# Low-part products of the down projection moved one up projection later, on one core

## The chip, the cores and the metric

The kernel runs on one core of a Trainium2 chip. The time is the device time of one execution in microseconds (us); of the kernel before there are three runs beside one profiled execution.

## What is computed

A causal convolution of 7 taps (weights from a softmax) over x (4 x 4096 x 192), then two layers on the 16384 rows, each an up projection to 2048, a nonlinearity, and a down projection back to 192:

```python
x = attn_out.reshape(B * S, D)
h = np.maximum(x @ w_in, 0.0);  x = h * h @ w_out            # layer 1
h = x @ w_in2;  g = np.where(h > 0.0, h, np.exp(np.minimum(h, 0.0)) - 1.0)
out = g @ w_out2                                             # layer 2
```

## The kernel before

Every fp32 product is made of three products of fp32r parts: high by high, high by low and low by high. The tokens go in 32 tiles of 512 columns. A tile's layer is a *half*: half 2b is layer 2 of tile b-1, half 2b+1 is layer 1 of tile b+1 (the first two halves, and the last two, are of one layer). A half has 16 steps of 128 rows of the 2048, in 8 *pairs* q = 0..7; in the text pairs are numbered through, so that pair 8 is the first of half 1.

For each pair n TensorE (PE) does three things. **up(n)**: 18 matmuls of 64 rows and 512 columns into two of the four banks `bank_h` (L303). **hi(n)**, the part of `down_project` at L356: 12 matmuls that read `act_hi`, into `bank_a` (outputs 0 to 127) and `bank_b` (the last 64 outputs, and products of low weights). **lo(n)**, at L378: 8 matmuls that read `act_lo`. The loops are written out by hand: up(n+1), hi(n), lo(n), and so on; each engine's program is its own list of instructions, kept in step by semaphores.

Between up(n) and hi(n), in layer 1, ScalarE (ACT) does two relus, two squares into `act_hi` (L473) and two squares into `act32` (L478); in layer 2 it does two exponentials, VectorE (DVE) makes `act32` (L620, L622), and ACT casts it to `act_hi` (L489). DVE then subtracts, `act_lo = act32 - act_hi` (`lo_part`, L614, two per pair). At the end of each half ACT copies one bank (`copy_a`, `copy_b`) and DVE adds the other (`add_a`, `add_b`), ACT moves the upper rows (`copy_b_lo`) and DVE adds them. ACT runs these copies between its two `act_hi` of the next half's first pair.

`reuse` lets ACT overwrite `act_hi`, and with it the rest of the pair's buffers, once the pair before last has been read by PE (`down_done`). DVE also computes the next tile's convolution: 14 instructions `tap` (L558, L561), in the first tile two or three per pair in pairs 0 to 5. ACT rounds the two convolution sums (`hi_x`), and waits for them in its own list; DVE subtracts them (`lo_x`), and SP then issues the transfer `swap_mov`, loads of weights, and the next x. In the first 72 us GpSimd (POOL) splits the weights of both layers (L259 to L281).

Of the kernel before, what the change touches and what calls it, by code (L numbers as in the profile page):

```python
# [14 lines left out]
def bass_conv_mlp_mlp_kernel(nc, x, weight, w_in1, w_out1, w_in2, w_out2, out):  # L15
# [8 lines left out]
    LAST = TILES - 1  # L24
# [17 lines left out]
    with ctx:  # L42
# [6 lines left out]
        def sem(name):  # L49
            return ctx.enter_context(nc.semaphore(name))  # L50
# [79 lines left out]
        elu_done = sem("elu_done")  # L130
        hi_ready = sem("hi_ready")
        lo_ready = sem("lo_ready")
        down_done = sem("down_done")
        part_a_done = sem("part_a_done")
        part_b_done = sem("part_b_done")
        a_done = sem("a_done")
# [11 lines left out]
        def pairs_before(b, h):  # L148
            return PAIRS * (2 * b + h)
# [136 lines left out]
        @block.tensor  # L286
        def _(pe):
            def up(b, kind, h, q):

                m, half = kind[h], 2 * b + h  # L290
                if q == 0:
                    pe.wait_ge(mov_lo_done, 2 * half)
                    pe.wait_ge(mov_swapped, 32 * half)
                    if m == 1:
                        pe.wait_ge(mov_doubled, 16 * (b + h))
                if kind == FIRST and h == 0 and q % CP == 0:
                    pe.wait_ge(w1_up_done[q // CP], 1)
                cols = slice(q * P, (q + 1) * P)
                products = [(mov, i, part, weights) for i, mov in ((0, mov_a), (2, mov_b), (1, mov_s))
                            for weights, part in ((up_hi, 0), (up_hi, 1), (up_lo, 0))]  # L300
                for n, (mov, i, part, weights) in enumerate(products):
                    for t, rows in enumerate(ROWS):
                        done = pe.matmul(bank_h[2 * (q % 2) + t][:, :], weights[m][rows, i, cols],  # L303
                                         mov[h][rows, part, :], start=n == 0, stop=n == len(products) - 1)
                done.then_inc(h_ready, 1)

            def first_ups():

                def product(q, weights, mov, i, part, start=False, stop=False):
                    for t, rows in enumerate(ROWS):  # L310
                        done = pe.matmul(bank_h[2 * q + t][:, :], weights[0][rows, i, q * P:(q + 1) * P],
                                         mov[0][rows, part, :], start=start, stop=stop)
                    return done

                pe.wait_ge(w1_up_hi_done, 1)

                for n in range(WARM):
                    for t, rows in enumerate(ROWS):
                        pe.matmul(bank_h[2 + t][:, 0:2 * P], up_hi[0][rows, 0, 0:P], up_hi[0][rows, 1, 0:2 * P],
                                  start=True, stop=True)  # L320
                pe.wait_ge(x0_b_lo_done, 2)
                pe.wait_ge(x0_b_doubled, 32)
                for q in range(2):
                    product(q, up_hi, mov_b, 2, 0, start=True)
                    product(q, up_hi, mov_b, 2, 1)
                pe.wait_ge(x0_a_hi_done, 1)
                for q in range(2):
                    product(q, up_hi, mov_a, 0, 0)
                pe.wait_ge(w1_up_done[0], 1)
                for q in range(2):  # L330
                    product(q, up_lo, mov_b, 2, 0)
                    product(q, up_lo, mov_a, 0, 0)
                pe.wait_ge(x0_s_hi_done, 2)
                pe.wait_ge(x0_a_lo_done, 1)
                for q in range(2):
                    product(q, up_hi, mov_a, 0, 1)
                    product(q, up_hi, mov_s, 1, 0)
                    product(q, up_lo, mov_s, 1, 0)
                pe.wait_ge(x0_s_lo_done, 2)
                for q in range(2):  # L340
                    product(q, up_hi, mov_s, 1, 1, stop=True).then_inc(h_ready, 1)

            def down_project(b, kind, h, q):
                half, before = 2 * b + h, STEPS * (2 * b + h) + 2 * q
                first, last = q == 0, q == PAIRS - 1

                used = first and not (kind == FIRST and h == 0)
                if used:
                    pe.wait_ge(a_done, half)
                if kind == FIRST and h == 0 and q % CP == 0:  # L350
                    pe.wait_ge(w1_down_done[q // CP], 1 if first else 2)
                def hi_products(t, columns, banks):
                    f, s = q + PAIRS * t, 2 * (q % 2) + t
                    for n, cols in enumerate(columns):
                        for rows, bank in zip(ROWS, banks):
                            pe.matmul(bank[:, :], down[kind[h]][rows, f, cols], act_hi[s][rows, :],  # L356
                                      start=first and t == 0 and n == 0, stop=False)

                pe.wait_ge(hi_ready, before + 1)
                hi_products(0, (HI_A, LO_A), bank_a)  # L360
                if not first:
                    hi_products(0, (HI_LO_B,), bank_b)
                pe.wait_ge(hi_ready, before + 2)
                hi_products(1, (HI_A, LO_A), bank_a)
                if used:
                    pe.wait_ge(halves_b_done, half)
                if first and kind == FIRST and h == 0:
                    pe.wait_ge(w1_down_done[0], 2)
                if first:
                    hi_products(0, (HI_LO_B,), bank_b)  # L370
                hi_products(1, (HI_LO_B,), bank_b)
                for t in range(2):
                    f, s = q + PAIRS * t, 2 * (q % 2) + t
                    w, lo, stop = down[kind[h]], act_lo[s], last and t == 1
                    pe.wait_ge(lo_ready, before + t + 1)
                    for cols, banks in ((HI_A, bank_a), (HI_LO_B, bank_b)):
                        for rows, bank in zip(ROWS, banks):
                            done = pe.matmul(bank[:, :], w[rows, f, cols], lo[rows, :], start=False, stop=stop)  # L378
                done.then_inc(down_done, 1)

            def steps(b, kind):
                for h in range(2):
                    for q in range(PAIRS):
                        if q + 1 < PAIRS:
                            if not (kind == FIRST and h == 0 and q == 0):
                                up(b, kind, h, q + 1)
                        elif h == 0:
                            up(b, kind, 1, 0)
                        elif kind != END:
                            if kind == FIRST:  # L390
                                pe.wait_ge(w2_done, 3 * CHUNKS)
                            up(b + 1, MIDDLE, 0, 0)
                        down_project(b, kind, h, q)

            first_ups()
            steps(0, FIRST)
            with pe.Fori(1, LAST) as b:
                steps(b, MIDDLE)
            steps(LAST, END)

        @block.scalar
        def _(act):
# [38 lines left out]

            def copy_a(half):

                act.wait_ge(down_done, PAIRS * (half + 1))
                act.wait_ge(a_done, half)
                act.copy(part_a[:, :], bank_a[0][:, :]).then_inc(part_a_done, 1)  # L446

            def copy_b(half):
                act.wait_ge(halves_b_done, half)
                act.copy(part_b[:, :], bank_b[1][:, :]).then_inc(part_b_done, 1)  # L450
# [7 lines left out]
            def reuse(b, h, q):  # L458

                if not (isinstance(b, int) and b == 0 and h == 0 and q < 2):  # L460
                    act.wait_ge(down_done, pairs_before(b, h) + q - 1)

            def relu_pair(b, h, q, between):
                rounds = relus_before(b, h) + 2 * q
# [61 lines left out]
            with act.Fori(1, LAST) as b:  # L526
                steps(b, MIDDLE)
            steps(LAST, END)
            copy_a(2 * LAST + 1)
            copy_b(2 * LAST + 1)  # L530
            copy_b_lo(2 * LAST + 1)

        @block.vector
        def _(dve):
# [75 lines left out]

            def lo_part(b, h, q, t):
                s = 2 * (q % 2) + t
                dve.wait_ge(hi_ready, STEPS * (2 * b + h) + 2 * q + t + 1)
                dve.tensor_tensor(act_lo[s][:, :], act32[s][:, :], act_hi[s][:, :].bitcast(F32), ALU.subtract)\  # L614
                   .then_inc(lo_ready, 1)
# [98 lines left out]
            with dve.Fori(1, LAST) as b:  # L714
                steps(b, MIDDLE)
            steps(LAST, END)
            add_a(2 * LAST + 1, 1)
            add_b(2 * LAST + 1)
            dve.wait_ge(out_stored, 32 * LAST)
            out_sum(2 * LAST + 1)  # L720

# [31 lines left out]
```

## Time and profile before

| | |
|---|---|
| median of 3 runs | 2251.95 us (2251.75 to 2252.23) |
| the profiled execution's own time | 2252.51 us |
| its span, first to last instruction | 2250.7 us |
| PE busy | 2225.6 us, 99% |
| PE weight loads | 1827.2 us, 81% |
| DVE busy | 1748.6 us, 78% |
| ACT busy | 1549.9 us, 69% |
| POOL busy | 45.7 us, 2% |
| mean granted TensorE clock | 0.996 |

Busy time of PE counts matmuls that overlap: two with 64 rows each run side by side. Where a row gives several instructions (x2), the length runs from the first start to the last end. The bracket at the end of a row is the engine's idle time before it and what ended it. The time of the profiled execution is 1.8 us longer than its span.

### The profile page before, as it was taken

The numbers are of one execution on the slowest core, as the hardware profiler recorded it, in microseconds if no ns is written. First come the engines' busy times: TensorE is split into PE (matmuls) and PEld (weight loads), VectorE is DVE, ScalarE is ACT, GpSimd is POOL, SyncE is SP. The second block draws the span as 40 slices with busy tenths as digits, with TensorE's granted clock in tenths as the row PEclk, the third lists the DMA queues.
The fourth block names the chain that finished last, engine by engine and source line by source line (L and its number), as shares of the span: only waits on it lengthen the run. The fifth ranks groups of instructions, "written<-read, shape, count | busy, mean of one in ns | idle before, by whom it ended". The sixth has DMA issues, their size and how long they took to land.

```text
span 2250.7 us, 50984 instructions
## 1 busy us (share of the span) xinstructions
PE 2225.6 (99%) x19504; PEld 1827.2 (81%) x19504; DVE 1748.6 (78%) x2907; ACT 1549.9 (69%) x2829; POOL 45.7 (2%) x35
## 2 busy tenths in 40 slices
PE   6999999999999999999999999999999999999998
PEld 5788888888888888888888888888888888888887
DVE  8778777787777777777877778777778777787777
ACT  5776667766677766677666776667776667776675
POOL 5200000000000000000000000000000000000000
PEclk9999999999999999999999999999999999999999
DMA  4110111110111101111101111011110111110101
GB/s 127 51 42 24 30 35 34 37 30 26 33 40 31 39 17 33 40 31 40 30 24 35 40 31 30 26 33 40 31 40 19 35 35 31 40 30 25 34 21 29
DMA packets 80727, 78.84 MB, mean 35 GB/s; under 512 B 5057, under 2 KB 70593, under 8 KB 80705
## 3 DMA queue, kind: packets, MB, share of 16 engines
q1 hardware_dynamic: 80128, 78.15, 13.4%
q10 hardware_dynamic: 576, 0.39, 0.1%
q8 instruction: 15, 0.25, 0.0%
q14 instruction: 8, 0.06, 0.0%
HBM read 24.26 MB, written 12.58 MB: 16 GB/s over the span
## 4 chain that ended last, share of the span: by engine, by line
PE 97%; DVE 2%; DMA 0%; issue 0%; ACT 0%; ACTq 0%; DVEq 0%; SPq 0%
PE bank_h L303 46%; PE bank_a L356 20%; PE bank_a L378 10%; PE bank_b L378 10%; PE bank_b L356 10%; DVE act_lo L614 1%; DMA x_cols<-in_x_dram 0%; DVE conv_b L561 0%; DVE conv_a L572 0%; DVE conv_b L572 0%; DVE conv_a L558 0%; DVE mov_a L577 0%; DVE sum_a L595 0%; ACT part_a L446 0%; ACT act_hi L473 0%
## 5 line engine op out<-in xcount | busy, mean ns | idle before, releaser
L614 DVE TENSOR_TENSOR act_lo<-act,act_hi 128x512 fp32r<-128x512 f32 x1024 | 687.2, 694 | 306.3 <-ACT act L478 285.9
L356 PE MATMUL bank_a<-act_hi,down 64*128 64x512 f32 x4096 | 621.9, 387 | 1.9 <-ACT act_hi L473 1.6
L489 ACT CAST act_hi<-act 128x512 fp32r<-128x512 f32 x512 | 318.9, 623 | 338.4 <-DVE act L622 337.2
L356 PEld LDWEIGHTS bank_a<-act_hi,down 64*128 64x128 f32 x4096 | 383.8, 184 | 84.4 <-POOL down L266 2.0
L468 ACT ACTIVATE relu<-bank_h 128x512 f32<-128x512 f32 x512 | 278.6, 596 | 225.8 <-PE bank_h L303 224.4
L378 PE MATMUL bank_a<-act_lo,down 64*128 64x512 f32 x2048 | 403.9, 391 | 7.8 <-DVE act_lo L614 7.8
L378 PE MATMUL bank_b<-act_lo,down 64*128 64x512 f32 x2048 | 399.8, 387 | 0.0
L356 PE MATMUL bank_b<-act_hi,down 64*128 64x512 f32 x2048 | 389.0, 387 | 0.0
L622 DVE TENSOR_TENSOR act<-bank_h,expo 128x512 f32<-128x512 f32 x512 | 354.1, 692 | 17.5
L484 ACT ACTIVATE expo<-bank_h 128x512 f32<-128x512 f32 x512 | 278.1, 595 | 106.4 <-PE bank_h L303 104.6
L303 PE MATMUL bank_h<-mov_b,up_hi 64*128 64x512 f32 x2040 | 315.7, 388 | 0.0
L303 PE MATMUL bank_h<-mov_a,up_hi 64*128 64x512 f32 x2040 | 315.5, 387 | 0.0
L303 PE MATMUL bank_h<-mov_s,up_hi 64*128 64x512 f32 x2040 | 315.2, 387 | 0.0
L478 ACT ACTIVATE act<-relu 128x512 f32<-128x512 f32 x512 | 294.9, 630 | 0.8
L473 ACT ACTIVATE act_hi<-relu 128x512 fp32r<-128x512 f32 x512 | 294.8, 632 | 0.0
L620 DVE TENSOR_SCALAR expo<-expo 128x512 f32<-128x512 f32 x512 | 215.3, 421 | 90.9 <-ACT expo L484 88.9
L378 PEld LDWEIGHTS bank_a<-act_lo,down 64*128 64x128 f32 x2048 | 192.1, 184 | 63.0 <-DVE act_lo L614 25.4
L303 PEld LDWEIGHTS bank_h<-mov_b,up_hi 64*128 64x128 f32 x2040 | 192.1, 185 | 40.4
L356 PEld LDWEIGHTS bank_b<-act_hi,down 64*128 64x128 f32 x2048 | 192.2, 184 | 40.3
L303 PEld LDWEIGHTS bank_h<-mov_a,up_hi 64*128 64x128 f32 x2040 | 191.9, 185 | 40.5
L303 PEld LDWEIGHTS bank_h<-mov_s,up_hi 64*128 64x128 f32 x2040 | 191.9, 185 | 40.3
L378 PEld LDWEIGHTS bank_b<-act_lo,down 64*128 64x128 f32 x2048 | 192.5, 184 | 37.5
(70 smaller groups left out, 1704.3 us busy)
## 6 DMA issues: line engine op xcount, KB each, us to landing
mov_s<-mov_a SPq DMA_DIRECT2D x126, 256.0 KB, 3.5
x_cols<-in_x_dram SPq DMA_DIRECT2D x32, 536.0 KB, 4.3
mov_b<-mov_b SPq DMA_DIRECT2D x32, 256.0 KB, 4.3
out_dram<-sum_a SPq DMA_DIRECT2D x32, 256.0 KB, 2.7
out_dram<-out_b SPq DMA_DIRECT2D x32, 128.0 KB, 2.4
raw_down<-in_moe_w_out_dram SPq DMA_DIRECT2D x16, 192.0 KB, 3.0
raw_up<-in_moe_w_in_dram SPq DMA_DIRECT2D x16, 128.0 KB, 3.1
raw_up<-in_moe_w_in_dram SPq DMA_DIRECT2D x16, 64.0 KB, 2.9
```

The costliest lines, as they stand in the source:

```text
L303: done = pe.matmul(bank_h[2 * (q % 2) + t][:, :], weights[m][rows, i, cols], mov[h][rows, part, :], start=n == 0, stop=n == len(products) - 1)
L356: pe.matmul(bank[:, :], down[kind[h]][rows, f, cols], act_hi[s][rows, :], start=first and t == 0 and n == 0, stop=False)
L378: done = pe.matmul(bank[:, :], w[rows, f, cols], lo[rows, :], start=False, stop=stop)
L468: act.activation(relu[s][:, :], bank_h[s][:, :], ACT.Relu).then_inc(relu_done, 1)
L473: act.activation(act_hi[s][:, :], relu[s][:, :], ACT.Square).then_inc(hi_ready, 1)
L478: act.activation(act32[s][:, :], relu[s][:, :], ACT.Square).then_inc(square_done, 1)
L484: act.activation(expo[t][:, :], bank_h[2 * (q % 2) + t][:, :], ACT.Exp).then_inc(exp_done, 1)
L489: act.copy(act_hi[s][:, :], act32[s][:, :]).then_inc(hi_ready, 1)
L614: dve.tensor_tensor(act_lo[s][:, :], act32[s][:, :], act_hi[s][:, :].bitcast(F32), ALU.subtract)\
L620: dve.tensor_scalar(expo[t][:, :], expo[t][:, :], 1.0, 1.0, ALU.min, ALU.subtract).then_inc(neg_done, 1)
L622: dve.tensor_tensor(act32[s][:, :], bank_h[s][:, :], expo[t][:, :], ALU.max).then_inc(elu_done, 1)
```

## The change

`down_project` is split in `down_hi` and `down_lo`. Within a half PE now does up(n+1), lo(n-1), hi(n); the last pair of a half does up, lo(n-1), hi(n), lo(n). In the last half, lo of pair 5 is held back too and runs with lo of pair 6 in front of hi of pair 7, and the very last lo does the `bank_b` products of both steps first, then those of `bank_a`, with a semaphore `last_b_done` between; ACT then does `copy_b` ahead of `copy_a` and DVE `add_b` ahead of `add_a`. `down_done` becomes two semaphores: `hi_read` (and `lo_ready`) for ACT, `lo_read` for DVE and for `copy_a`. No instruction of computation is added or taken away.

```diff
-            def down_project(b, kind, h, q):
+            def down_hi(b, kind, h, q):
...
-                hi_products(1, (HI_LO_B,), bank_b)
+                hi_products(1, (HI_LO_B,), bank_b).then_inc(hi_read, 1)
+
+            def lo_products(kind, h, q, t, cols, banks):
+                f, s = q + PAIRS * t, 2 * (q % 2) + t
+                for rows, bank in zip(ROWS, banks):
+                    done = pe.matmul(bank[:, :], down[kind[h]][rows, f, cols], act_lo[s][rows, :],
+                                     start=False, stop=q == PAIRS - 1 and t == 1)
+                return done
+
+            def down_lo(b, kind, h, q):
+                before = STEPS * (2 * b + h) + 2 * q
                 for t in range(2):
-                    f, s = q + PAIRS * t, 2 * (q % 2) + t
-                    w, lo, stop = down[kind[h]], act_lo[s], last and t == 1
                     pe.wait_ge(lo_ready, before + t + 1)
-                    for cols, banks in ((HI_A, bank_a), (HI_LO_B, bank_b)):
-                        for rows, bank in zip(ROWS, banks):
-                            done = pe.matmul(bank[:, :], w[rows, f, cols], lo[rows, :], start=False, stop=stop)
-                done.then_inc(down_done, 1)
+                    lo_products(kind, h, q, t, HI_A, bank_a)
+                    done = lo_products(kind, h, q, t, HI_LO_B, bank_b)
+                done.then_inc(lo_read, 1)
+
+            def very_last_lo(b, kind, h, q):
+                before = STEPS * (2 * b + h) + 2 * q
+                for t in range(2):
+                    pe.wait_ge(lo_ready, before + t + 1)
+                    done = lo_products(kind, h, q, t, HI_LO_B, bank_b)
+                done.then_inc(last_b_done, 1)
+                for t in range(2):
+                    done = lo_products(kind, h, q, t, HI_A, bank_a)
+                done.then_inc(lo_read, 1)
...
-                        down_project(b, kind, h, q)
+                        the_end = kind == END and h == 1
+                        if q > 0 and not (the_end and q == PAIRS - 2):
+                            if the_end and q == PAIRS - 1:
+                                down_lo(b, kind, h, q - 2)
+                            down_lo(b, kind, h, q - 1)
+                        down_hi(b, kind, h, q)
+                        if q == PAIRS - 1:
+                            (very_last_lo if the_end else down_lo)(b, kind, h, q)
...
 def copy_a:
-                act.wait_ge(down_done, PAIRS * (half + 1))
+                act.wait_ge(lo_read, PAIRS * (half + 1))
...
 def reuse:
-                    act.wait_ge(down_done, pairs_before(b, h) + q - 1)
+                    act.wait_ge(hi_read, pairs_before(b, h) + q - 1)
+                    act.wait_ge(lo_ready, 2 * (pairs_before(b, h) + q - 1))
...
+            act.wait_ge(last_b_done, 1)
+            copy_b(2 * LAST + 1)
             copy_a(2 * LAST + 1)
-            copy_b(2 * LAST + 1)
             copy_b_lo(2 * LAST + 1)
...
 def lo_part:
+                if t == 0 and not (isinstance(b, int) and b == 0 and h == 0 and q < 2):
+                    dve.wait_ge(lo_read, pairs_before(b, h) + q - 1)
                 dve.wait_ge(hi_ready, STEPS * (2 * b + h) + 2 * q + t + 1)
...
+            add_b(2 * LAST + 1)
             add_a(2 * LAST + 1, 1)
-            add_b(2 * LAST + 1)
```

## Rows read from the trace of the kernel before

**Rows 1.** The page: busy time, share of the span, instructions.
```profile
PE 2225.6 (99%) x19504; PEld 1827.2 (81%) x19504; DVE 1748.6 (78%) x2907; ACT 1549.9 (69%) x2829; POOL 45.7 (2%) x35
```

**Rows 2.** Timeline of PE, first 80 us: start, length, engine, line, operation, count, idle before.
```profile
24.12 0.50 PE L378 MATMUL bank_a<-act_lo,down 64*128 64x512 f32 x2 [2.27 <-DVE act_lo L614]
...
26.35 0.80 PE L378 MATMUL bank_a<-act_lo,down 64*128 64x512 f32 x2 [1.50 <-DVE act_lo L614]
...
56.06 0.53 PE L378 MATMUL bank_a<-act_lo,down 64*128 64x512 f32 x2 [1.75 <-DVE act_lo L614]
...
63.03 0.62 PE L303 MATMUL bank_h<-mov_a,up_hi 64*128 64x512 f32 x4
...
72.13 0.50 PE L378 MATMUL bank_a<-act_lo,down 64*128 64x512 f32 x2 [0.77 <-DVE act_lo L614]
```

**Rows 3.** Windows view: us, busy time of PE, PEld, DVE, ACT, POOL, then granted clock.
```profile
50.00:52.00 2.00, 2.00 (x12) 1.63 (x10) 1.96 (x2) 0.00 (x0) 1.92 (x2) 0.50 0.64 127
```

**Rows 4.** Timeline of DVE, first 80 us.
```profile
30.25 1.53 DVE L561 SCALAR_TENSOR_TENSOR conv_a<-x_cols,tap_w,conv_a 128x512 f32<-128x512 f32 x2
34.13 1.29 DVE L614 TENSOR_TENSOR act_lo<-act,act_hi 128x512 fp32r<-128x512 f32 x2 [2.35 <-ACT act L478]
...
39.06 1.87 DVE L614 TENSOR_TENSOR act_lo<-act,act_hi 128x512 fp32r<-128x512 f32 x2 [0.99 <-ACT act L478]
...
49.64 5.24 DVE L561 SCALAR_TENSOR_TENSOR conv_b<-x_cols,tap_w,conv_b 128x512 f32<-128x512 f32 x3
...
65.83 1.04 DVE L558 TENSOR_SCALAR conv_a<-x_cols,tap_w 128x512 f32<-128x512 f32 x1
...
69.37 2.71 DVE L614 TENSOR_TENSOR act_lo<-act,act_hi 128x512 fp32r<-128x512 f32 x2
```

**Rows 5.** Timeline of POOL, first 80 us.
```profile
35.41 2.38 POOL L259 TENSOR_TENSOR up_lo<-raw_up,up_hi 128x768 fp32r<-128x768 f32 x1 [6.84 <-ACT up_hi L406]
...
54.29 1.17 POOL L266 TENSOR_TENSOR down<-raw_down,down 128x256 fp32r<-128x256 f32 x1
```

**Rows 6.** Timeline of SP's queue: issues of transfers.
```profile
49.74 1.15 SPq L193 DMA_DIRECT2D mov_s<-mov_a  x2
...
58.80 0.58 SPq L170 DMA_DIRECT2D x_cols<-in_x_dram  x1
```

**Rows 7.** DMA view, 50 to 75 us: issues, KB each, us to landing.
```profile
x_cols<-in_x_dram SPq DMA_DIRECT2D x1, 536.0 KB, 5.3
```

**Rows 8.** Timeline of PE in the main loop, one later half.
```profile
1010.00 0.62 PE L303 MATMUL bank_h<-mov_a,up_hi 64*128 64x512 f32 x4
...
1035.84 0.39 PE L303 MATMUL bank_h<-mov_a,up_hi 64*128 64x512 f32 x2
```

**Rows 9.** Timeline of PE around the start of half 2.
```profile
104.90 1.07 PE L356 MATMUL bank_a<-act_hi,down 64*128 64x512 f32 x8
...
106.26 0.40 PE L378 MATMUL bank_a<-act_lo,down 64*128 64x512 f32 x2
...
106.76 0.50 PE L378 MATMUL bank_a<-act_lo,down 64*128 64x512 f32 x2
```

**Rows 10.** Timeline of DVE around the start of half 2.
```profile
103.76 0.69 DVE L595 TENSOR_TENSOR sum_a<-bank_a,part_a 128x512 f32<-128x512 f32 x1
104.82 0.69 DVE L599 TENSOR_TENSOR sum_b<-bank_b,part_b 128x512 f32<-128x512 f32 x1 [0.37 <-ACT part_b L450]
```

**Rows 11.** The last of 31 such stalls before the last tile.
```profile
2180.14 0.50 PE L378 MATMUL bank_a<-act_lo,down 64*128 64x512 f32 x2
```

**Rows 12.** The chain that ended last, 2239 us on: start, length, what.
```profile
2239.11 0.02 issue
...
2241.68 0.73 PE bank_a L356 x4
...
2244.62 0.59 ACT part_a L446
...
2247.28 0.68 DVE out_b L603
```

More of the change, by code:

```diff
@@ L132, in bass_conv_mlp_mlp_kernel @@
         lo_ready = sem("lo_ready")
-        down_done = sem("down_done")
+        hi_read = sem("hi_read")
+        lo_read = sem("lo_read")
+        last_b_done = sem("last_b_done")
         part_a_done = sem("part_a_done")
@@ L341, in first_ups @@
                     product(q, up_hi, mov_s, 1, 1, stop=True).then_inc(h_ready, 1)
-            def down_project(b, kind, h, q):
+            def down_hi(b, kind, h, q):
                 half, before = 2 * b + h, STEPS * (2 * b + h) + 2 * q
-                first, last = q == 0, q == PAIRS - 1
+                first = q == 0
                 used = first and not (kind == FIRST and h == 0)
@@ L355, in hi_products @@
                         for rows, bank in zip(ROWS, banks):
-                            pe.matmul(bank[:, :], down[kind[h]][rows, f, cols], act_hi[s][rows, :],
-                                      start=first and t == 0 and n == 0, stop=False)
+                            done = pe.matmul(bank[:, :], down[kind[h]][rows, f, cols], act_hi[s][rows, :],
+                                             start=first and t == 0 and n == 0, stop=False)
+                    return done
                 pe.wait_ge(hi_ready, before + 1)
@@ L370, in down_project @@
                     hi_products(0, (HI_LO_B,), bank_b)
-                hi_products(1, (HI_LO_B,), bank_b)
+                hi_products(1, (HI_LO_B,), bank_b).then_inc(hi_read, 1)
[4 more added lines that the diff above has]
+                                     start=False, stop=q == PAIRS - 1 and t == 1)
+                return done
+            def down_lo(b, kind, h, q):
+                before = STEPS * (2 * b + h) + 2 * q
                 for t in range(2):
-                    f, s = q + PAIRS * t, 2 * (q % 2) + t
-                    w, lo, stop = down[kind[h]], act_lo[s], last and t == 1
                     pe.wait_ge(lo_ready, before + t + 1)
-                    for cols, banks in ((HI_A, bank_a), (HI_LO_B, bank_b)):
-                        for rows, bank in zip(ROWS, banks):
-                            done = pe.matmul(bank[:, :], w[rows, f, cols], lo[rows, :], start=False, stop=stop)
-                done.then_inc(down_done, 1)
+                    lo_products(kind, h, q, t, HI_A, bank_a)
[10 more added lines that the diff above has]
+                done.then_inc(lo_read, 1)
             def steps(b, kind):
```

## The prediction

> **What bounds the kernel now.** I read the page first. PE is busy for 2225.6 us of 2250.7 [rows 1], so the whole gain of any reordering lies in PE's 25 us of idle time, in stretches where its clock is halved, and in small gaps that busy time hides because matmuls overlap. So I then went through PE's timeline from start to end and took the difference between each start and the one that a steady pace would give. The steady pace: six pairs take 1035.84 - 1010.00 = 25.84 us, 4.307 us a pair [rows 8]. With 38 matmuls a pair that is 0.1134 us each: up 2.04 us, hi 1.36 us, lo 0.91 us. Three places depart from it.
>
> *The first tile.* PE waits for `act_lo` again and again: 2.27 and 1.50 us in lo(0), 1.75 us in lo(5), 0.77 us in lo(8) [rows 2]; lo(4) waits too. DVE is late. While POOL splits weights, a tap takes 5.24/3 = 1.75 us, against 1.53/2 = 0.77 us with POOL idle [rows 4]. After the longest waits PE's granted clock is 0.50 for some us, 1.2 instead of 2.4 GHz [rows 3].
>
> *The main loop.* Each layer-2 half has one small stall, in its first pair: the second step of lo starts at 106.76, 0.50 us behind the first instead of 0.454, and takes 0.50 instead of 0.39 [rows 9]. That is 0.05 + 0.11 = 0.16 us. It recurs up to 2180.14 in 31 rounds [rows 11] and once more in the last half. Its cause is that DVE does `add_a` (103.76) and `add_b` (104.82, behind `copy_b`) in front of `lo_part` [rows 10].
>
> *The end.* up of the last pair is complete at 2239.11; hi of that pair has to wait for exponential, DVE and cast until 2241.68; the last matmul is done at 2244.60, and the tail to the end of the last DVE add is 2247.28 + 0.68 - 2244.60 = 3.36 us [rows 12].
>
> **The change, part by part.** *lo one up projection later, main loop.* No matmul is added. lo(8) is now due after hi(8) and up(10), 2.04 us later, so its 0.16 us stall should go. 32 halves x 0.16 = 5.1 us. The price is order at a half's end: lo(6) runs between up(8) and hi(7), so the last lo of a half, on which `copy_a` waits, ends 0.91 us later after up(8). `copy_a` stands between ACT's two `act_hi`, so the second `act_hi`, `copy_b`, both adds, `lo_part` and the following exponentials all come up to 0.9 us later. But PE's own deadlines for hi(8) and hi(9) also come 0.91 us later, for the same lo products now stand in front of them. Worked through on the distances of [rows 9, 10]: `add_a` ends 103.76 + 0.69 = 104.45, hi(8) starts 104.90, and both move by the same 0.9: 0.45 us to spare. `add_b` ends at 105.51; the first `bank_b` product comes at 104.90 + 0.91 = 105.81, so 0.3 us to spare. For hi(10) I find about 0.1 us to spare at its second step, too little to be sure. Bounds of this part: 0 (the stall moves to hi) and 6.3 us (a round lasts (2180.14 - 106.76)/30 = 69.11 us, 0.20 more than 16 x 4.307 = 68.91, so 0.04 us of it I can't place). I take 5.1. In layer-1 halves, in the same way, nothing waits.
>
> *The new waits.* ACT's `reuse` needs hi(n-2) and DVE's lo(n-2), both done before the old `down_done`: cost nothing. DVE's `lo_part` of pair n waits for PE's lo(n-2), which is done 0.91 us after up(n); DVE gets to that place after relu, square and square, or exponential, DVE and cast, over 2 us after up(n) (2239.11 to 2241.68 in the last pair [rows 12]). It costs nothing; if it did wait, the taps and sums behind it on DVE would be late too.
>
> *The first tile.* up(2) now stands where PE waits for lo(0): PE was free at 24.12 - 2.27 = 21.85, up(2) fits until 23.9, lo(0) still ends at 26.8 for DVE hands over its second part then, and hi(1) follows at once. That is 2.0 us and more for PE, but from here DVE is the bound, not PE. DVE loses its two idle times before lo(2) and lo(3), 2.35 + 0.99 us [rows 4]. Earlier squares also let ACT round the fourth weight chunk some 5 us sooner, so POOL's long run, 35.41 to 55.46 [rows 5], slides to about 30.3 to 50.4. Four or five DVE instructions that now run alone at 0.77 us will then take 1.75; as many at the other end are freed. The 3.3 us of idle removed had been 1 us under POOL and 2.3 us free of it, so I take the end of the taps at 52.8, 2.0 us before 54.8 (bounds 1.0 and 3.3). `lo_x` of the first sum comes later instead, about 50.5 for 49.6, since it now lies wholly inside POOL's run; SP's queue behind it (swap, eight weight loads and more) shifts from 49.74 and issues the next x at 59.7 for 58.80; it lands 5.3 us later, at 65.0 [rows 6, 7].
>
> What do these two make of PE? up(8) must wait for `lo_x` of the second sum: taps end 52.8, then ACT's cast, relu and squares, DVE's two `lo_part` and the subtraction, about 5.5 us as before without POOL, so 58.3 against 63.03 [rows 2]: 4.7 us won at this point. From there PE needs 2.04 + 0.91 + 1.36 + 0.91 + 2.04 + 1.36 + 2.04 = 10.7 us to lo(8), at 69.0. But DVE starts the next tile's first tap at 65.0 instead of 65.83, behind x, so lo(8) ends at 71.3 instead of 72.08 [rows 4]. PE waits again, and is then 0.8 us earlier plus the up(10) that it has already done, 2.04 us: **2.8 us** is what the first tile gives. In [rows 3] 12 matmuls ran in 2 us where the steady pace is 17.6; the low stretch around it is nearly twice as long, so one costs PE an estimated 1.7 us. This wait covers it, unless it falls behind it. Bounds: 0.8 and 6.
>
> The Trainium skill (SBUF - State Buffer, the section on how its two sides are reached) says that DVE instructions with two SBUF inputs and GpSimd lock a shared port pair for a whole instruction, and the other blocks fully. The trace agrees: 1.75 against 0.77 us [rows 4]. Were there no such lock, DVE would be through its taps about 10 us sooner, and this part would be worth some 6 us instead of 2.8.
>
> *The end.* With lo(5) and lo(6) both in front of the last hi, PE has 1.36 + 0.91 + 0.91 = 3.2 us of work after the last up, more than the 2.57 us to `act_hi`; lo needs DVE's parts at +4.5, which are ready at about 2.57 + 1.0 (second cast) + 0.7 (subtraction) = +4.3. So the whole idle goes: before, 2244.60 - 2239.11 = 5.49 us, for work of 4.54: 0.95 us. In the tail `copy_b` starts 0.45 us before PE ends; then `add_b`, `copy_b_lo` (ACT has done `copy_a` in between) and the last add: 0.62 + 0.69 + 0.03 + 0.62 + 0.1 + 0.68 = 2.76 us from `last_b_done`, 2.31 after PE's end, against 3.36: 1.05 us. The first store is issued later, still ahead of the second. Sum 2.0 us (bounds 1 and 2.3).
>
> **Sum.** 5.1 + 2.8 + 2.0 = 9.9 us. The profiled execution would go from 2252.5 to 2242.6; the median of the runs is 0.5 us below it, so 2251.95 - 9.9 = 2242.0.
>
> **Rivals.**
> (a) *The stall of the layer-2 halves moves instead of going*: hi(10) waits for `act_hi`, which now comes 0.9 us later. For: 0.1 us to spare. Against: PE's deadlines move as well. Gain of the loop 0 to 1: 2247.
> (b) *The first tile gives more*, since DVE's slowing is less than I reckon or x comes earlier, and PE's 4.7 us at up(8) stand: with lo(8) not waited for, 6 us, so 2238.5.
> (c) *Another half-clock stretch behind lo(8)*. The clock fell after waits of such length before [rows 2, 3]. PE would wait up to 2.3 us in front of lo(8), and nothing hides what follows: 1.7 us, at most 3.4: 2244 to 2245.5. The Trainium skill (TensorE: Matmul & The Clock Gate, Part 1) says that an idle enough PE is set to half rate whatever work follows, which would make it 2243.7; the trace shows such a fall after some waits, and after the 0.77 us of lo(8) none.
> (d) *Slower*: the later `copy_a` drags the whole layer-2 chain and hi of several pairs misses its `act_hi` in each round. It decides once a round loses more than (2.8 + 2.0)/31 = 0.15 us more than the stall removed. With 0.9 us a round, the full delay: 31 x 0.9 - 4.8 - 0 = 23 us over, 2275; with half, 2261.
> (e) *It does nothing*, because every wait is only moved by one pair and DVE bounds the first tile anyway: only the end's 2 us, 2250.
>
> **Chances.** My forecast 0.45, (a) 0.14, (b) 0.15, (c) 0.16, (d) 0.04, (e) 0.06. What this kernel's measurement can tell from no change is 0.2%, 4.5 us, so faster means below 2247.4: forecast, (b), (c) and some two thirds of (a), 0.85; same 0.11, slower 0.04. Range: (b)'s 2238 to 2248, which holds (a) and (c) and leaves out (d), (e) and some of (b).
>
> **What would show it.** In the changed kernel's PE timeline: no late second step of lo in the first pair of layer-2 halves, and rounds of 68.95 instead of 69.11 us; waits on `act_lo` in the first tile at lo(4), lo(5) and lo(8), with up(8) near 58.3 and lo(8) done near 71.8; in the last half no wait before `act_hi`, and 2.3 us from the last matmul to the last add. Wrong it would be if PE waited for `act_hi` or `bank_a` sums in every round, or if PE's pace of 4.307 us a pair changed, which nothing here makes it do.

## The result, and the profile after

| | before | changed |
|---|---|---|
| median | 2251.73 us (2251.36 to 2252.44, 10 runs) | 2245.84 us (2245.36 to 2247.31, 10 runs) |
| ratio to before | | 0.9975, 95% interval 0.9967 to 0.9984 |
| profiled execution, its span | 2252.51, 2250.7 us | 2245.70, 2243.8 us |

The change makes the kernel 5.9 us, 0.26%, faster; by the interval it is 3.6 to 7.4 us. The forecast was 9.9 us, 2242.0. The two profiled spans lie 6.9 us apart, because the trace of before comes from an execution 0.8 us above its median.

The page of the changed kernel, its line of PE, with as many matmuls as before [rows 1]:

```profile
PE 2219.9 (99%) x19504; PEld 1858.4 (83%) x19504; DVE 1742.4 (78%) x2907; ACT 1541.8 (69%) x2829; POOL 44.6 (2%) x35
```

PE's timeline of the first tile; up(2), lo(4), lo(5), up(8), hi(8) and hi(9), to be held against [rows 2]:

```profile
21.93 0.66 PE L305 MATMUL bank_h<-mov_a,up_hi 64*128 64x512 f32 x4
...
49.33 0.50 PE L380 MATMUL bank_a<-act_lo,down 64*128 64x512 f32 x2 [2.23 <-DVE act_lo L650]
...
56.05 0.41 PE L380 MATMUL bank_a<-act_lo,down 64*128 64x512 f32 x2
...
58.43 0.74 PE L305 MATMUL bank_h<-mov_a,up_hi 64*128 64x512 f32 x4
...
67.70 1.20 PE L359 MATMUL bank_a<-act_hi,down 64*128 64x512 f32 x8 [1.68 <-DVE sum_a L628]
...
72.54 0.62 PE L359 MATMUL bank_a<-act_hi,down 64*128 64x512 f32 x4
```

up(2) has moved into the wait of lo(0), as meant. The wait of lo(5), 1.75 us before, has gone, but lo(4) now waits 2.23 us for its first part, where it waited 1.08 before. up(8) starts at 58.43 for 63.03, 4.6 us earlier; in the new order lo(6) is still to do at that point, so PE's own lead is 3.7 us. Then comes a wait that the trace of the kernel before does not show: hi(8) stands 1.68 us for DVE's `add_a` (now L628). hi(9) starts at 72.54; before it was 74.75, so 2.2 us are left. This is the distance between two single executions; what it is worth is taken up behind the three part kernels below.

DVE in the same stretch: three taps and `lo_part` of pair 4, the last three taps of tile 1 and `lo_part` of pair 5, the first tap of tile 2, `add_a`:

```profile
42.81 4.79 DVE L594 SCALAR_TENSOR_TENSOR conv_b<-x_cols,tap_w,conv_b 128x512 f32<-128x512 f32 x3
47.53 2.88 DVE L650 TENSOR_TENSOR act_lo<-act,act_hi 128x512 fp32r<-128x512 f32 x2
...
50.94 2.31 DVE L594 SCALAR_TENSOR_TENSOR conv_b<-x_cols,tap_w,conv_b 128x512 f32<-128x512 f32 x3
53.17 1.29 DVE L650 TENSOR_TENSOR act_lo<-act,act_hi 128x512 fp32r<-128x512 f32 x2
...
65.28 0.54 DVE L591 TENSOR_SCALAR conv_a<-x_cols,tap_w 128x512 f32<-128x512 f32 x1 [3.42 <-DMA x_cols<-in_x_dram]
...
66.97 0.68 DVE L628 TENSOR_TENSOR sum_a<-bank_a,part_a 128x512 f32<-128x512 f32 x1
```

lo(4) waits because its `lo_part` stands behind three taps that take 4.79 us with POOL at work. The taps end at 53.2 (POOL was quiet from 49.9 on: three taps in 2.31 us, against 5.24 [rows 4]). The first tap of tile 2 waited 3.42 us for x, and `add_a` stands behind the two taps. SP's issue of that x, behind eight weight loads:

```profile
60.12 0.58 SPq L172 DMA_DIRECT2D x_cols<-in_x_dram  x1
```

The half-clock stretch that is left, granted clock in the column behind the five busy times, to be held against [rows 3]:

```profile
52.00:54.00 2.00, 2.00 (x12) 1.60 (x12) 1.97 (x4) 0.71 (x2) 0.00 (x0) 0.50 0.89 211
```

For the main loop I keep the prediction's names: 8, 9 and 10 are the first three pairs of a layer-2 half (in the rows of half 2 that follow they are, numbered through, 16, 17 and 18). PE, hi(10): its first step's last products and the second step:

```profile
111.76 0.39 PE L359 MATMUL bank_b<-act_hi,down 64*128 64x512 f32 x2
111.99 0.71 PE L359 MATMUL bank_a<-act_hi,down 64*128 64x512 f32 x4
```

the same second step in the trace of the kernel before, with the products behind it:

```profile
114.36 0.63 PE L356 MATMUL bank_a<-act_hi,down 64*128 64x512 f32 x4
114.84 0.39 PE L356 MATMUL bank_b<-act_hi,down 64*128 64x512 f32 x2
```

and the last of the 30 such starts in the changed kernel, one for each round of the loop:

```profile
2113.91 0.72 PE L359 MATMUL bank_a<-act_hi,down 64*128 64x512 f32 x4
```

A round lasts (2113.91 - 111.99)/29 = 69.03 us, against 69.11. The 0.16 us stall at lo(8) of [rows 9] has gone. In its place the second step of hi(10) takes 0.71 us instead of 0.62. Before, the same step already cost a little: its next products start 0.48 us after it instead of 0.45, which is most of the 0.04 us a round that the prediction could not place. ACT's rows say why: its own order is act_hi(9), `copy_b_lo`, the cast of the next tile's convolution, and only then the exponentials of pair 10, whose `act_hi` ends at 111.93:

```profile
106.61 0.62 ACT L521 CAST act_hi<-act 128x512 fp32r<-128x512 f32 x1 [0.43 <-DVE act L658]
107.26 0.62 ACT L487 COPY sum_b_lo<-sum_b 64x512 f32<-64x512 f32 x1
107.90 0.62 ACT L470 CAST mov_a<-conv_a 128x512 fp32r<-128x512 f32 x1
108.43 1.08 ACT L516 ACTIVATE expo<-bank_h 128x512 f32<-128x512 f32 x2
...
111.30 0.63 ACT L521 CAST act_hi<-act 128x512 fp32r<-128x512 f32 x1 [0.43 <-DVE act L658]
```

In these rows PE's weight loads run 0.22 us ahead of their matmuls (that of the first step is at 111.09, its matmul at 111.31), so the one for the second step was due near 111.77. The program's wait for `act_hi` stands in front of the load too; it started at 111.97, after an idle time of 0.25 us:

```profile
111.09 0.41 PEld L359 LDWEIGHTS bank_a<-act_hi,down 64*128 64x128 f32 x4
...
111.97 0.30 PEld L359 LDWEIGHTS bank_a<-act_hi,down 64*128 64x128 f32 x4 [0.25 <-ACT act_hi L521]
```

The end, from the chain of waits: the last up, `copy_b`, `copy_b_lo`, the last add:

```profile
2231.18 2.04 PE bank_h L305 x18
...
2238.27 0.59 ACT part_b L481
...
2239.61 0.62 ACT sum_b_lo L487
...
2240.33 0.68 DVE out_b L636
```

No wait stands between the last up and the last hi any more. From the end of the last up to the end of the span it was 2250.7 - 2239.11 = 11.59 us [rows 12]; now it is 2243.8 - 2233.22 = 10.58 with 0.91 us more work in it, lo of pair 5 of that half: 1.9 us won.

### The profile page after: what moved, and what is told of

The parts are those of the page before. It is cut to its first block, busy times and chain, and to the rows that moved or that the text cites. A ratio compares the mean times of both kernels' runs of the same rounds, so it can differ in the third digit from the quotient of the medians.

```text
span 2243.8 us, 51931 instructions
## 1 busy us (share of the span) xinstructions
PE 2219.9 (99%) x19504; PEld 1858.4 (83%) x19504; DVE 1742.4 (78%) x2907; ACT 1541.8 (69%) x2829; POOL 44.6 (2%) x35
## 4 chain that ended last, share of the span: by engine, by line
PE 97%; DVE 1%; ACT 1%; DMA 0%; SPq 0%; issue 0%; ACTq 0%; DVEq 0%
PE bank_h L305 46%; PE bank_a L359 20%; PE bank_b L380 10%; PE bank_b L359 10%; PE bank_a L380 10%; DVE act_lo L650 0%; DMA x_cols<-in_x_dram 0%; ACT act_hi L505 0%; PE bank_h L313 0%; ACT relu L500 0%; ACT act L510 0%; DVE conv_b L605 0%; SPq L184 0%; DVE conv_b L594 0%; DMA mov_b<-mov_b 0%
```

## The experiments

Each is timed against the kernel before on the same chip. That baseline was 2251.7, 2252.2 and 2252.3 us in the three sittings, so differences between kernels of two sittings are good to about 1 us.

| kernel | median us | ratio to before, 95% interval |
|---|---|---|
| only the last half | 2249.47 | 0.9986 (0.9977 to 0.9995) |
| only the first tile | 2250.25 | 0.9993 (0.9984 to 1.0002) |
| only the loop | 2249.47 | 0.9987 (0.9978 to 0.9997) |
| changed, casts later | 2243.51 | 0.9959 (0.9945 to 0.9972) |
| changed, sums first | 2243.83 | 0.9960 (0.9947 to 0.9974) |
| changed, POOL later | 2240.37 | 0.9945 (0.9932 to 0.9959) |
| changed, all three | 2239.82 | 0.9943 (0.9929 to 0.9957) |
| all three, taps behind | 2235.85 | 0.9929 (0.9916 to 0.9943) |
| the same, POOL not held back | 2239.63 | 0.9945 (0.9931 to 0.9958) |
| before, POOL later | 2248.30 | 0.9984 (0.9975 to 0.9993) |

### The change in three parts

A condition per half chooses between holding lo back and the old order. This is the first kernel's; in the second it is `kind != FIRST`, in the third `kind == FIRST or (kind == END and h == 1)`, and these two also have the old order of copies and adds at the end. All three have the semaphores of the changed kernel.

```diff
+                        if not (kind == END and h == 1):
+                            down_hi(b, kind, h, q)
+                            down_lo(b, kind, h, q)
+                            continue
```

Only the last half:

> Only the last half is as in the changed kernel (lo held back, lo of pairs 5 and 6 in front of the last hi, bank_b first, copy_b and add_b first); every other half does hi, lo as before. Theory A (each part of the gain stands by itself; the end's two terms, 0.95 and 1.05 us, are what the traces of before and after show together as 1.9): 1.9 us less than the kernel before, 2249.8. Rival B (the end hides behind the stores, so that only PE's 0.95 counts): 2250.8.

Only the first tile's two halves:

> Only the first two halves hold lo back; main loop and end as before. Theory A: up(1 of the second half's second pair) is reached 2.2 us earlier, the distance 74.75 to 72.54 between the two traces: 2.2 us less, 2249.5. Rival B (the rest of the gain comes with it, since the halved clock at the start goes away): 3.5 us less, 2248.2.

Only the loop (third half to last but one):

> lo is held back from the third half to the last but one; the first two and the last half do hi, lo as before. Theory A (the stall of 0.16 us a round is removed and one of some 0.08 us at hi of the third pair comes instead): a round of 69.03 for 69.11 us, 31 rounds, 2.5 us less, 2249.2. Rival B (the stall was worth its whole 0.16 us, and what is missing in the changed kernel is lost elsewhere): 5 us less, 2246.7.

Measured: 2.2, 1.5 and 2.2 us less than 2251.7. They add up to 5.9, the whole gain. For the last half the interval, 1.1 to 5.2 us less, can't tell 1.9 from 1.0 by itself; the median is nearer to A, and in its trace the stretch from the start of `copy_b` to the end of the last add is 2.74 us long, as in the changed kernel. For the loop, rival B's 5 us lies at the edge of the interval (0.9978 is 5.0 us less), but the rounds of its trace last 69.03 us: A. The first tile alone gave less than the 2.2 us expected, and its interval takes in zero. Its profiled execution, 1.6 us above its median, shows where this part varies: behind the wait of hi(8) the clock is halved, which the trace of the changed kernel does not show at that place. Windows view, PE's clock behind the busy times:

```profile
68.00:72.00 4.00, 4.00 (x22) 3.20 (x24) 4.00 (x4) 1.99 (x4) 4.00 (x3) 0.57 0.00 0
```

The traces of these kernels also tell how much of the first tile's 2.2 us is the change. I split each profiled execution where hi of the third half's first pair starts, in the changed kernel at 102.70:

| profiled execution | order in the first tile | that hi starts, us | from there to the end, us |
|---|---|---|---|
| before | old | 104.90 | 2145.8 |
| only the last half | old | 104.24 | 2143.4 |
| only the loop | old | 106.78 | 2143.1 |
| only the first tile | lo held back | 104.05 | 2146.0 |
| changed | lo held back | 102.70 | 2141.1 |
| changed, casts later | lo held back | 104.34 | 2137.4 |

The right column is steady: over all the traces of this study, kernels with the same loop and the same end agree there within 0.4 us. The loop gives 2.7 there, the end 2.4, both 4.7. The column beside it is not: kernels with the same order differ by up to 2.5 us. In the kernel with the loop alone, whose first tile has the old order, hi(8) waits for `add_a` as well, and PE's first up products run at half clock from about 15 us on, which they don't in the traces of the kernel before and of the changed one:

```profile
14.50 1.48 PE L313 MATMUL bank_h<-mov_b,up_hi 64*128 64x512 f32 x8 [1.90 <-DMA mov_b<-mov_b]
...
68.33 1.21 PE L359 MATMUL bank_a<-act_hi,down 64*128 64x512 f32 x8 [1.84 <-DVE sum_a L631]
```

So neither the wait of hi(8) nor a half-clock stretch belongs to the new order alone, and one pair of traces does not measure this part. The median gain of 5.9 us less the 4.7 us of the right column leaves 1.2 us for it, and the kernel with the first tile alone has 1.5, with an interval that takes in zero.

### Casts later

```diff
-                        if kind == MIDDLE and h == 0 and q in (1, 2):
-                            hi_x(b + 1, 1, q - 1)
+                        if kind == MIDDLE and h == 0 and q in (3, 4):
+                            hi_x(b + 1, 1, q - 3)
...
-                        if kind == MIDDLE and h == 0 and q in (2, 3):
-                            lo_x(b + 1, 1, q - 2)
+                        if kind == MIDDLE and h == 0 and q in (4, 5):
+                            lo_x(b + 1, 1, q - 4)
```

> The changed kernel, with ScalarE's two casts of the next tile's convolution (and VectorE's two subtractions behind them) in pairs 3 to 5 of the layer-2 half instead of 1 to 3. Theory A (hi of the third pair waits because the cast stands in front of its exponentials): the wait before the second step of that hi goes, rounds of 68.92 for 69.03 us, 3.4 us less than the changed kernel, 2242.4. Rival B (VectorE's later lo_part is what delays it, or the rest of a round is the loop's own): no change, 2245.8. Rival C (the cast makes a later pair wait instead): 2245.8, with the wait at hi of the fifth or sixth pair.

PE's timeline of this kernel, hi(10), both steps:

```profile
112.96 0.66 PE L359 MATMUL bank_a<-act_hi,down 64*128 64x512 f32 x4
...
113.64 0.66 PE L359 MATMUL bank_a<-act_hi,down 64*128 64x512 f32 x4
```

The second step starts 0.68 us after the first and takes no longer (both 0.66): the stall is gone, and it is nowhere else, for all 30 rounds that the trace shows last 68.90 or 68.91 us. Theory A; B and C fall. 31 rounds times 0.12 us are 3.7 us. The median fell by 2.3 only. The rest is again in the first tile, which this edit doesn't touch: in the profiled execution hi(8) waited 2.52 us and ran at half clock behind it,

```profile
68.38 2.08 PE L359 MATMUL bank_a<-act_hi,down 64*128 64x512 f32 x8 [2.52 <-DVE sum_a L628]
```

while the fastest of the five runs is at 2241.89, 3.9 us below the changed kernel's median. In this trace the part behind the first tile is 3.7 us shorter than in the changed kernel's (2137.4 for 2141.1), the whole of what the rounds give, and the part before it 1.6 us longer. That this wait accounts for the missing 1.4 us in each of the runs is inferred from the one trace.

### Sums first

```diff
                     for q in range(PAIRS):
-                        tile_taps(b, kind, h, q)
+                        taps_last = kind == FIRST and h == 1 and q == 0
+                        if not taps_last:
+                            tile_taps(b, kind, h, q)
                         if kind[h] == 0:
                             bank_sums(b, kind, h, q)
...
                                 lo_part(b, h, q, t)
+                            if taps_last:
+                                tile_taps(b, kind, h, q)
```

> The changed kernel, with VectorE's first two taps of tile 2 behind the bank sums and lo_part of the second half's first pair instead of in front. Theory A (PE waits at 65.9 to 67.7 for add_a, which stands behind a tap that waits for x): hi(8) starts near 65.9, lo(8) isn't late either, hi(9) near 70.3 for 72.5: 2.2 us less than the changed kernel, 2243.6. Rival B (POOL, not x, makes VectorE late there): lo(8) still waits, 0.5 us less, 2245.3.

DVE and PE of this kernel, the second half's start (`add_a`, first tap; hi(8), then lo(9)):

```profile
64.67 0.69 DVE L628 TENSOR_TENSOR sum_a<-bank_a,part_a 128x512 f32<-128x512 f32 x1 [2.73 <-ACT part_a L477]
...
68.06 2.07 DVE L591 TENSOR_SCALAR conv_a<-x_cols,tap_w 128x512 f32<-128x512 f32 x1
```

```profile
65.89 1.07 PE L359 MATMUL bank_a<-act_hi,down 64*128 64x512 f32 x8
...
74.42 0.50 PE L380 MATMUL bank_a<-act_lo,down 64*128 64x512 f32 x2 [0.66 <-DVE act_lo L650]
```

hi(8) runs at 65.89 for 67.70, without a wait, and lo(8) isn't late; 2.0 us less in the median. Theory A. But hi(9) at 70.20 is 2.3 us early, and part of it is given back at lo(9), which waits 0.66 us: up(12) is at 77.00, against 78.22.

### POOL later

```diff
+            pool.wait_ge(tap_done, 2 * TAPS)
             for c in range(CHUNKS):
                 cols = chunk_cols(c)
                 pool.wait_ge(w2_loaded[c], 96)
```

> The changed kernel, with POOL waiting for the end of the first tile's taps before it splits the weights of layer 2. Theory A (VectorE is slowed by POOL, 1.6 us a tap for 0.77, and is what bounds the first tile): taps end near 48 for 53.2, lo(4) and lo(5) wait little, up(8) near 55 for 58.4, and with x earlier hi(9) near 69.5 for 72.5: 3 us less than the changed kernel, 2242.8. Rival B (the second tile's start is bound by x's transfer, which SP issues behind eight weight loads): the early gain is lost at hi(8), 1 us less at most, 2244.8. Rival C (layer 2's weights come too late for the first layer-2 half): slower, 2250 or more.

DVE, the last three taps of tile 1 and two taps of tile 2; then PE, up(8) and the longest wait that is left:

```profile
42.54 2.32 DVE L595 SCALAR_TENSOR_TENSOR conv_b<-x_cols,tap_w,conv_b 128x512 f32<-128x512 f32 x3
...
62.00 4.04 DVE L595 SCALAR_TENSOR_TENSOR conv_a<-x_cols,tap_w,conv_a 128x512 f32<-128x512 f32 x2
```

```profile
52.75 0.74 PE L306 MATMUL bank_h<-mov_a,up_hi 64*128 64x512 f32 x4 [0.95 <-DVE mov_b L611]
...
74.77 0.77 PE L381 MATMUL bank_a<-act_lo,down 64*128 64x512 f32 x2 [2.15 <-DVE act_lo L651]
```

Three taps take 2.32 us with POOL idle and two take 4.04 us with POOL busy, in one kernel: 0.77 against 2.0 us each. up(8) is at 52.75 for 58.43. The gain, 5.5 us, is nearly twice the 3 expected; I had put the taps' end at 48 and it came near 44.9. B falls: x, too, was issued earlier (51.70 for 60.12, behind SP's swap at 42.65 for 51.04). C falls as well. What remains moved behind: 2.15 us in front of lo(10).

### All three together

> The changed kernel with all three: casts later, sums first, POOL later. Theory A (the three are independent): 3.4 + 2.2 + 3 = 8.6 us less than the changed kernel, 2237.2. Rival B (sums first and POOL later remove the same wait): 3.4 + 3 = 6.4 less, 2239.4.

6.0 us instead of 8.6: neither sum. PE's timeline and its clock:

```profile
70.20 0.50 PE L381 MATMUL bank_a<-act_lo,down 64*128 64x512 f32 x2 [2.47 <-DVE act_lo L651]
...
71.89 0.79 PE L381 MATMUL bank_a<-act_lo,down 64*128 64x512 f32 x2 [0.92 <-DVE act_lo L651]
```

```profile
74.00:76.00 2.00, 2.00 (x12) 1.50 (x12) 2.00 (x5) 0.11 (x1) 0.00 (x0) 0.50 0.00 0
```

In this kernel VectorE's `lo_part` of pair 9 stands behind four taps, all of them slowed by POOL, whose work has been moved under them. PE waits 2.47 and 0.92 us and then runs at half clock for some 5 us. The gain of the casts is there in full: split as in the table above, the part behind the first tile takes 2137.4 us, as with the casts alone. What is missing is in the first tile.

### Taps behind lo_part

`taps_last` is true for the first tile's whole second half, so lo_part never waits for a tap there.

```diff
-                        taps_last = kind == FIRST and h == 1 and q == 0
+                        taps_last = kind == FIRST and h == 1
```

> Like the kernel with all three edits, but all of tile 2's taps in the first tile's second half stand behind lo_part of their pair, not only the first two. Theory A (what is left there is that VectorE's lo(9) stands behind four taps slowed by POOL: PE waits 2.5 and 0.9 us for it and then runs at half clock): lo(9) is done near 68.5 for 71.9, no half-clock stretch, 3 to 5 us less than all three, 2236. Rival B (VectorE's whole work under POOL is too much there, in any order): the wait moves to lo(10), 1 us less at most, 2239.

> The same without holding POOL back: casts later and tile 2's taps behind lo_part. Theory A (POOL's slowing of VectorE in pairs 2 to 5 alone costs PE 4 to 5 us, by 53.3 for 58.4 at up(8)): 4 us more than with POOL later, 2240. Rival B (it is x's transfer and the second half's taps that matter, the first half catches up): within 1 us of it.

2235.85 us: 4.0 less than all three, 10.0 less than the changed kernel, 16.5 less than before. It is the fastest kernel of the study. Its PE waits in the first tile after 40 us are these two, and no stretch at half clock follows in its trace:

```profile
52.69 0.74 PE L306 MATMUL bank_h<-mov_a,up_hi 64*128 64x512 f32 x4 [1.82 <-DVE mov_b L611]
...
73.89 0.50 PE L381 MATMUL bank_a<-act_lo,down 64*128 64x512 f32 x2 [1.52 <-DVE act_lo L651]
```

Without holding POOL back it is 2239.63, 3.8 us more: theory A in both, though in the first lo(10) does wait, 1.52 us, as rival B had it.

### The kernel before, POOL later

> The kernel before the change with POOL alone held back until the first tile's taps are done. Theory A (the waits of lo(4) and lo(5) and the half-clock stretches behind them, 7 us together in the trace before, are POOL's slowing of VectorE, and lo in its old place has no trouble without it): 6 to 7 us less than before, 2245.5, so that holding lo back is then worth only what loop and end give. Rival B (lo's old place stalls PE even without POOL, at lo(0), lo(4), lo(8)): 3 us less, 2248.7.

2248.30, so 4.0 us less: nearer to B. PE's longest waits for `act_lo` in its first tile, lo(0), lo(1), lo(2), lo(8) and lo(10):

```profile
24.37 0.50 PE L379 MATMUL bank_a<-act_lo,down 64*128 64x512 f32 x2 [0.69 <-DVE act_lo L615]
...
30.08 0.50 PE L379 MATMUL bank_a<-act_lo,down 64*128 64x512 f32 x2 [0.96 <-DVE act_lo L615]
...
36.09 0.50 PE L379 MATMUL bank_a<-act_lo,down 64*128 64x512 f32 x2 [0.80 <-DVE act_lo L615]
...
64.64 0.50 PE L379 MATMUL bank_a<-act_lo,down 64*128 64x512 f32 x2 [1.50 <-DVE act_lo L615]
...
75.65 0.50 PE L379 MATMUL bank_a<-act_lo,down 64*128 64x512 f32 x2 [1.55 <-DVE act_lo L615]
```

Those at lo(4) and lo(5), with their half-clock stretches, are gone. Those of lo(0) and lo(8) stay, with other lengths (0.69 and 1.50 us), and new ones stand at lo(1), lo(2), lo(9) and lo(10). In the first two POOL was not yet held back, so they are again the difference between executions; those of the second half fall where POOL now works. By the medians holding lo back is worth 2248.3 - 2240.4 = 7.9 us with POOL out of the way, against 5.9 with POOL in it. The two medians are of two sittings, and in the two traces, split as in the table above, 5.0 of it lies behind the first tile; that the first tile gives more with POOL out of the way isn't shown.

## Why the prediction was right, and what was mis-sized

The direction and the three places were right, and the range held the result. The forecast itself was not near: two of the three terms came out about half as large as I had put them. The range held that because its upper end was set by rivals (a) and (c), and (a) happened by half.

**The loop, forecast 5.1, is 2.5 by the rounds (31 x 0.08), 2.7 by the traces and 2.2 by the medians with the loop alone.** This is the term that made the forecast too large. The stall at lo(8) went as worked out, all 0.16 us. The step that failed is "for hi(10) I find about 0.1 us to spare at its second step": `act_hi` was ready 0.06 us before the matmul was due, but not before the load of its weights was, some 0.2 us ahead; so 0.1 us to spare is a stall of 0.1. Rival (a) happened by half: hi(10) does wait for `act_hi`. It waits because the copies come later and the cast of the next tile stands between them and the exponentials; with the casts moved the rounds last 68.91 us, which is 16 x 4.307, and the 0.04 us a round that I couldn't place are gone with it.

**The first tile, forecast 2.8, is 2.2 between the two traces, but 1.2 (what is left of the 5.9) to 1.5 (the kernel with it alone) by the medians, and by itself not clear of zero.** Much of the chain came as put: DVE as the bound, the taps' end at 53.2 (52.8), up(8) at 58.4 (58.3), x issued at 60.1 (59.7) and landed at 65.3 (65.0). The step that failed is the last: I let lo(8) wait, and named only `lo_part` behind the late tap, but `add_a` is behind it too, and hi(8) needs the bank. So PE stood 1.7 us at hi(8) instead of at lo(8). I had listed what the later `copy_a` holds up for the loop and not done it for this half. I had also looked for waits at lo(4), lo(5) and lo(8); in the trace they are at lo(0) to lo(4) and hi(8), and none at lo(5). And I took one profiled execution for the kernel: its up(8) at 63.03 is late, for in the kernel with the loop alone, in the old order too, up(8) starts at 59.97.

**The end, forecast 2.0, is 1.9 by the chain, 2.4 by the traces and 2.2 by the medians with the last half alone.** Both terms came as worked out: no wait is left in front of hi, and from the start of `copy_b` to the end of the last add it is 2240.33 + 0.68 - 2238.27 = 2.74 us, where I had 2.76 from `last_b_done`.

Three sums of the prediction don't come out as written, none by much: the terms of that tail add up to 2.74; (b) is 2251.95 - 5.1 - 6 - 2.0 = 2238.9, not 2238.5; and 12 matmuls for 17.6, over a stretch nearly twice as long, cost some 1.2 us, not 1.7. The 1.7 is about right all the same: in the trace up(6) and hi(5) took 5.0 us from 49.11 on instead of 3.4.

**The rivals.** (c), a half-clock stretch behind the late wait, isn't in the trace of the changed kernel, but it is in those of five others that wait at this place or up to two pairs behind it (the first tile alone, the loop alone, casts later, POOL later, all three). The loop alone has the old order there, so (c) isn't the price of the change alone. The changed kernel's runs range over 1.95 us, and the four slowest of the ten, 2246.1 and more, are the four with the mean granted clock at 0.997 or 0.998, which fits (c) happening in some executions; a trace of such a run was not taken, so this is argued. (b) did not happen, for lo(8)'s wait only changed its name. (d) and (e) did not happen: the loop alone and the last half alone each gain, and the rounds are shorter.

**The new waits** cost nothing visible, but for one: in the first tile ACT's `reuse` waits for `lo_part` once, 0.2 us, before `act_hi` of pair 5.

**POOL's share.** The Trainium skill (SBUF - State Buffer, the section on its two separate sides) says that a DVE instruction with two SBUF inputs and a GpSimd instruction lock one port pair against each other for a whole instruction. The runs agree (0.77 us a tap with POOL idle, 2.0 with POOL busy), and the slowing was worth more than I had put on it: with POOL held back in pairs 2 to 5 the kernel took 5.5 us less, where I had reckoned 3 (6 for 2.8) for the first tile without any slowing.

## What to carry to other kernels

When a piece of work is moved to a later place, list everything that then waits in another queue, on every engine, and take the time at which weights are to be loaded, not that of the matmul, as the deadline; 0.1 us to spare was none. Where a stall sits behind an engine that is bound by something else, here VectorE by GpSimd's work, each reordering pays only until the next wait: three edits worth 2.3, 2.0 and 5.5 us alone were worth 6.0 together, and a fourth that took the last queued work from in front of `lo_part` gave 4.0 more. A change that gains in three places by some 2 us each can be timed one part at a time, and the parts then show which term of the sum was off. But a single profiled execution stands for the kernel only where it is steady, here from the third half on: before that, executions of the same order lay up to 2.5 us apart, more than the part was worth.

## What the hardware showed that I had not expected

With GpSimd at work in the same stretch, a fused multiply-add of 128 x 512 on VectorE took 1.6 to 2.0 us (4.79 us for three, 4.04 for two), against 0.77 us without, in the kernel before as in the changed ones. PE's clock is the less sure part: the wait of 1.82 us in the fastest kernel was followed by full clock, and so was that of 1.68 us at hi(8) in the changed one, but those of 1.78 and 1.84 us at hi(8) in the kernels with the first tile alone and the loop alone by half; the length of one wait alone doesn't tell. In five of the twelve traces PE's first up products already ran at half clock, from about 15 us on, and hi(0) then starts 1.3 to 1.9 us later.
